# The pass on the low part goes last in a two-network MoE kernel's split products

### What is the reference?

```python
h = mab(inducing, x)                  # 32 x 128, softmax over all tokens
x = mab(x, h)                         # 12480 x 128, softmax over 32
h1 = x @ w_in1
y = np.maximum(0.01 * h1, h1) @ w_out1
h2 = y @ w_in2
out = (h2 * (1.0 / (1.0 + np.exp(-1.702 * h2)))) @ w_out2
```

### What was edited?

In the groups of three passes the pass `w_hi` x low part moves from the first place to the last, and the group's wait is split: one wait for the rounded part ahead of the first pass, one for the low part ahead of the third. For the first 21 tiles ScalarE writes `relu_hi` ahead of `leaky`, each with a signal of its own.

```diff
+                        pe.wait_ge(relu_hi_ready, t * TILES + f + 1)
+                        nc.tensor.matmul(y, w_tile(w_out1_lo, f), relu_hi[:, f % DEPTH, 0:n], start=(f == 0), stop=False)
+                        nc.tensor.matmul(y, w_tile(w_out1_hi, f), relu_hi[:, f % DEPTH, 0:n], start=False, stop=False)
                         pe.wait_ge(relu_split, t * TILES + f + 1)
-                        nc.tensor.matmul(y, w_tile(w_out1_hi, f), relu_lo[:, f % DEPTH, 0:n], start=(f == 0), stop=False)
-                        nc.tensor.matmul(y, w_tile(w_out1_lo, f), relu_hi[:, f % DEPTH, 0:n], start=False, stop=False)
-                        last = nc.tensor.matmul(y, w_tile(w_out1_hi, f), relu_hi[:, f % DEPTH, 0:n], start=False,
+                        last = nc.tensor.matmul(y, w_tile(w_out1_hi, f), relu_lo[:, f % DEPTH, 0:n], start=False,
                                                 stop=(f == TILES - 1))
...
-                        hi_first = t == CHUNKS - 1 and f == TILES - 1
...
-                        if hi_first:
-                            pe.wait_ge(gelu_ready, t * TILES + f + 1)
-                        else:
-                            pe.wait_ge(gelu_split, t * TILES + f + 1)
-                            nc.tensor.matmul(out, w_tile(w_out2_hi, f), gelu_lo[:, f % DEPTH, 0:n], start=(f == 0), stop=False)
-                        nc.tensor.matmul(out, w_tile(w_out2_lo, f), gelu_hi[:, f % DEPTH, 0:n], start=False, stop=False)
-                        last = nc.tensor.matmul(out, w_tile(w_out2_hi, f), gelu_hi[:, f % DEPTH, 0:n], start=False,
-                                                stop=(f == TILES - 1 and not hi_first))
-                        if hi_first:
-                            pe.wait_ge(gelu_split, t * TILES + f + 1)
-                            last = nc.tensor.matmul(out, w_tile(w_out2_hi, f), gelu_lo[:, f % DEPTH, 0:n], start=False, stop=True)
+                        pe.wait_ge(gelu_ready, t * TILES + f + 1)
+                        nc.tensor.matmul(out, w_tile(w_out2_lo, f), gelu_hi[:, f % DEPTH, 0:n], start=(f == 0), stop=False)
+                        nc.tensor.matmul(out, w_tile(w_out2_hi, f), gelu_hi[:, f % DEPTH, 0:n], start=False, stop=False)
+                        pe.wait_ge(gelu_split, t * TILES + f + 1)
+                        last = nc.tensor.matmul(out, w_tile(w_out2_hi, f), gelu_lo[:, f % DEPTH, 0:n], start=False,
+                                                stop=(f == TILES - 1))
...
                         if f == 0:
-                            pe.wait_ge(y_split, t + 1)
+                            pe.wait_ge(y_hi_ready, t + 1)
...
-                        nc.tensor.matmul(h2, w_tile(w_in2_hi, f), y_lo[:, t % 2, 0:width(t)], start=True, stop=False)
-                        nc.tensor.matmul(h2, w_tile(w_in2_lo, f), y_hi[:, t % 2, 0:width(t)], start=False, stop=False)
-                        nc.tensor.matmul(h2, w_tile(w_in2_hi, f), y_hi[:, t % 2, 0:width(t)], start=False,
+                        nc.tensor.matmul(h2, w_tile(w_in2_lo, f), y_hi[:, t % 2, 0:width(t)], start=True, stop=False)
+                        nc.tensor.matmul(h2, w_tile(w_in2_hi, f), y_hi[:, t % 2, 0:width(t)], start=False, stop=False)
+                        if f == 0:
+                            pe.wait_ge(y_split, t + 1)
+                        nc.tensor.matmul(h2, w_tile(w_in2_hi, f), y_lo[:, t % 2, 0:width(t)], start=False,
                                          stop=True).then_inc(h2_ready, 1)
...
                         if n < HI_BY_ACT:
-                            nc.scalar.activation(leaky[:, p % DEPTH, 0:w], h1, ACT.Prelu, alpha=SLOPE)
-                            nc.scalar.activation(relu_hi[:, p % DEPTH, 0:w], h1, ACT.Prelu, alpha=SLOPE).then_inc(relu_ready, 1)
+                            nc.scalar.activation(relu_hi[:, p % DEPTH, 0:w], h1, ACT.Prelu, alpha=SLOPE).then_inc(relu_hi_ready, 1)
+                            nc.scalar.activation(leaky[:, p % DEPTH, 0:w], h1, ACT.Prelu, alpha=SLOPE).then_inc(relu_ready, 1)
...
-                            dve.wait_ge(relu_hi_ready, n - HI_BY_ACT + 1)
+                            dve.wait_ge(relu_hi_ready, n + 1)
```

### What does the profiler show before the change?

How to read it: one execution, slowest core, us unless ns; L and a number is a source line. 1 busy time by engine, 2 the same in 40 slices (tenths; PEclk the granted TensorE clock), 3 DMA queues, 4 the chain that set the end, 5 groups by cost and what they waited for, 6 DMA issues and landing times.

```text
span 968.3 us, 12416 instructions
## 1 busy us (share of the span) xinstructions
PE 956.1 (99%) x4502; PEld 779.8 (81%) x4502; DVE 750.2 (77%) x1368; ACT 671.1 (69%) x1307; POOL 24.7 (3%) x43
## 2 busy tenths in 40 slices
PE   8999999999999999999999999999999999999998
PEld 6658787787888788888888888888888888888887
DVE  3679789787778877788777778777778777778764
ACT  4587666668676666867666766766766766776766
POOL 6400000000000000000000000000000000000000
PEclk9999999999999999999999999999999999999999
DMA  9200000000000000000000000000010000000000
GB/s 362 79 1 11 16 7 22 13 10 22 10 13 22 11 11 22 1 22 21 2 22 21 1 22 21 2 22 23 0 22 21 3 21 22 2 21 21 3 10 21
DMA packets 47675, 23.67 MB, mean 24 GB/s; under 512 B 43392, under 2 KB 47104, under 8 KB 47104
## 3 DMA queue, kind: packets, MB, share of 16 engines
q1 hardware_dynamic: 47184, 22.39, 8.2%
q10 hardware_dynamic: 432, 0.51, 0.2%
HBM read 10.60 MB, written 6.39 MB: 18 GB/s over the span
## 4 chain that ended last, share of the span: by engine, by line
PE 93%; ACT 3%; DMA 2%; DVE 2%; SPq 0%; issue 0%; DVEq 0%; ACTq 0%
PE ps L507 9%; PE ps L529 9%; PE ps L508 9%; PE ps L509 9%; PE ps L530 9%; PE ps L531 9%; PE ps L462 9%; PE ps L464 9%; PE ps L463 9%; PE ps L481 9%; DMA x_t<-x_transposed 2%; PE ps L342 1%; PE ps L426 1%; DVE relu_lo L804 1%; ACT leaky L612 1%; ACT relu_hi L613 0%
## 5 line engine op out<-in xcount | busy, mean ns | idle before, releaser
L633 ACT ACTIVATE gelu<-ps 128x500 f32<-128x500 f32 (+1 forms) x400 | 235.2, 588 | 264.9 <-PE ps L531 264.9
L815 DVE TENSOR_TENSOR gelu_lo<-gelu,gelu_hi 128x500 fp32r<-128x500 f32 (+1 forms) x400 | 271.3, 678 | 166.7 <-ACT gelu_hi L634 166.5
L804 DVE TENSOR_TENSOR relu_lo<-leaky,relu_hi 128x500 fp32r<-128x500 f32 (+1 forms) x400 | 271.2, 678 | 19.2 <-ACT relu_hi L613 6.2
L634 ACT ACTIVATE gelu_hi<-ps 128x500 fp32r<-128x500 f32 (+1 forms) x400 | 233.0, 582 | 0.0
L615 ACT ACTIVATE leaky<-ps 128x500 f32<-128x500 f32 (+1 forms) x379 | 225.6, 595 | 0.0
L462 PE MATMUL ps<-relu_lo,w_out_hi 128*128 128x500 f32 (+1 forms) x400 | 158.1, 395 | 2.5 <-DVE relu_lo L804 2.4
L802 DVE CAST relu_hi<-leaky 128x500 fp32r<-128x500 f32 (+1 forms) x379 | 155.7, 411 | 5.1 <-ACT leaky L615 5.1
L529 PE MATMUL ps<-y_lo,w_in_hi 128*128 128x500 f32 (+1 forms) x400 | 155.5, 389 | 0.9 <-ACT gelu_hi L634 0.8
L507 PE MATMUL ps<-gelu_lo,w_out_hi 128*128 128x500 f32 (+1 forms) x399 | 155.7, 390 | 0.0
L508 PE MATMUL ps<-gelu_hi,w_out_lo 128*128 128x500 f32 (+1 forms) x400 | 155.6, 389 | 0.0
L509 PE MATMUL ps<-gelu_hi,w_out_hi 128*128 128x500 f32 (+1 forms) x400 | 155.2, 388 | 0.0
(11 more groups left out here) (114 smaller groups left out, 583.0 us busy)
## 6 DMA issues: line engine op xcount, KB each, us to landing
x_t<-x_transposed SPq DMA_DIRECT2D x5, 960.0 KB, 15.3
a_stack<-hi_t SPq DMA_DIRECT2D x176, 15.6 KB, 1.8
a_stack<-lo_t SPq DMA_DIRECT2D x176, 15.6 KB, 1.8
w_out_sb<-w_out SPq DMA_DIRECT2D x2, 1024.0 KB, 12.6
w_in_sb<-w_in SPq DMA_DIRECT2D x2, 1024.0 KB, 13.6
out_chunks<-out_sb SPq DMA_DIRECT2D x3, 240.0 KB, 2.7
x_t<-x_transposed ACTq DMA_DIRECT2D x2, 240.0 KB, 4.2
x_t<-x_transposed SPq DMA_DIRECT2D x2, 240.0 KB, 4.0
```

The costliest lines, as they stand in the source:

```text
L804: nc.vector.tensor_tensor(relu_lo[:, p % DEPTH, 0:w], leaky[:, p % DEPTH, 0:w], relu_hi[:, p % DEPTH, 0:w].bitcast(fp32), ALU.subtract).th ...
L815: nc.vector.tensor_tensor(gelu_lo[:, f % DEPTH, 0:w], gelu[:, f % DEPTH, 0:w], gelu_hi[:, f % DEPTH, 0:w].bitcast(fp32), ALU.subtract).the ...
```

### How fast was the old version?

| | |
|---|---|
| time, median of 3 runs (lowest to highest) | 969.71 us (969.62 to 971.45) |
| the profiled execution's own time / its span | 970.53 us / 968.3 us |
| PE busy | 956.1 us, 99% of the span |
| PEld busy | 779.8 us, 81% |
| DVE busy | 750.2 us, 77% |
| ACT busy | 671.1 us, 69% |
| chain that ended last | PE 93%, ACT 3%, DMA 2%, DVE 2% |
| granted TensorE clock | 1.00 of full speed |

### What did the forecast say?

The prediction took TensorE to bound the kernel where the change acts; gains of 1.2, 0.2 and 0.1 us, with nothing for added waits, gave 969.7 - 1.5 = 968.2 us, range 966.6 to 970.0 us.

### Did it help?

The kernel needs nearly the same time, 0.14% more.

Over 22 runs of each, the changed kernel took 971.53 us (median, 970.92 to 973.41) and the kernel before 970.20 us (969.60 to 971.98). The ratio is 1.0014 with a 95% interval of 1.0008 to 1.0020: 0.8 to 1.9 us slower. The profiled execution took 971.02 us, its span is 968.9 us.

What follows compares the result with a forecast made beforehand.

Steps and rivals of the forecast that it cites:

- can therefore win only where TensorE stands still: Whole kernel: TensorE's matmuls stay as they are, so gains come only in three idle places, 1.5 us in all.
- The reason given: Steady stage: a step's ten matmuls start 2.26 us apart, one about every 0.226 us, with or without a wait before them.
- this term: TensorE's busy time, about 904 us for all 400 steps: matmuls, weight loads and shapes left as they are, no change counted.
- satisfied waits leave the spacing unchanged: About 824 added waits on TensorE: those already satisfied leave the spacing of starts as it is, counted as nothing.
- The danger that the prediction named: Added wait between passes delays the next weight load: 0.33 not 0.226 us, 824 times 0.10 us, 1052 us; slower: chance 0.06.
- The gain at the start: 45 to 75 us, 21 tiles with two ScalarE activations each: less TensorE waiting for the low part, counted as 1.2 us.
- each critical round: Loop at 45 to 75 us: two of three passes run before the low part is there, 0.45 us shorter per round.
- The two small gains: Stall after an activation table switch, 0.2 us back, and the end of the kernel, 0.1 us at most.
- The stall behind the change of activation tables: 0.8 us stall, placed before the second network's second product, for the gelu tile: earlier passes upstream may give back 0.2 us.
- The tail: End of the kernel: last tile already runs its high part first, so 0.1 us at most, in the tile before it.

### Why was the prediction wrong?

**The main cause.** The change made the kernel 1.33 us slower (971.53 against 970.20 us) because the new order of the passes makes TensorE, which has one stall of 0.8 us in the steady part and is otherwise busy there, start its matmuls on average 0.4 ns further apart: from the first matmul of the third chunk to that of the twenty-fifth 352 steps of ten matmuls took 804.98 us where they had taken 803.69, and the tail after them 66.94 where it had taken 66.67. With the new order alone, all waits as before, the same stretch took 804.97 us; with the added waits alone it took 803.69. When all rows that the matmuls stream were moved to start addresses that are alike (2048 bytes apart, not 2000), the distance of two starts, which had gone from 219 to 255 ns in a fixed pattern, stayed between 225 and 228 ns (all between 500 and 895 us), and both orders took the same to a nanosecond, 435.20 us over the last 12 full chunks, where they had differed by 0.72 us. So the loss is not in the low part's place as such: with rows 2000 bytes apart the distances depend on where the streamed rows start, and the new order has these rows follow each other in a way that costs more in sum. That is shown for this layout and the one with like starts; by what rule a succession of starts sets a distance is not.

**The step that failed.** The prediction said that the change leaves the ten matmuls, their weight loads and their shapes as they are, and "can therefore win only where TensorE stands still". It looked for gains and losses in idle time alone and put the change in TensorE's busy time at nothing. It was not nothing: the steady stretch grew by 1.29 us, of which its one stall accounts for 0.03. The reason given was that ten matmuls take 2.26 us, one about every 0.226 us, whether or not a wait stands between. To two decimals that could not show a loss of 3.7 ns a step, and a trace of the old order alone could not give the sum of the new one. But it held a warning: its distances were not uniform, 219 to 236 ns with a few of 254 or 255, in a pattern of four steps. With this term right, and the start still at the 1.2 us of the forecast, the time would have come out some 0.5 us above the kernel before (1.33 less the 0.83 that the start fell short), an estimate from these numbers.

**The waits.** That satisfied waits leave the spacing unchanged was right: with the added waits alone the kernel took 970.18 us, the kernel beside it 970.03. The danger that the prediction named, a weight load held back behind an added wait so that each of 824 costs 0.10 us, did not occur.

**The gain at the start.** It was forecast at 1.2 us and measured 0.37 us from the first matmul of the first product to that of the third chunk (0.46 us with the change made only there). The forecast let two of a tile's three passes run before its low part is there, and counted 0.45 us for each critical round. The mechanism was right, the size was not: TensorE's wait for the low part fell from 2.5 to 1.7 us, and by the twentieth tile TensorE was 0.92 us ahead, but ScalarE, busy for 26.6 of 30 us, only 0.46 us. At 73.69 us TensorE waited 0.43 us until ScalarE had read its first gelu tile out of a PSUM bank, and was left with ScalarE's lead. That is the 0.46 us of the kernel with the change at the start alone; the other 0.09 us went to the new order's wider spacing before the third chunk.

**The two small gains.** The stall behind the change of activation tables was forecast to shrink by 0.2 us and stayed (0.82 us before, 0.85 after). The matmul that waits there is one of the second network's first product (`w_in2`), for a PSUM bank that ScalarE has to read; the prediction placed it before the second product. The tail was forecast 0.1 us shorter and grew by 0.27 us; with the rows at like addresses the tail is 66.43 us in both orders, so that loss goes the way of the steady one.

**The sum.** Start, steady stretch and tail give -0.37 + 1.29 + 0.27 = +1.19 us from one profiled execution of each kernel, against +1.33 us between the medians (0.8 to 1.9 us with the interval).

**What stays open.** Which part of the address matters (the layout moved every streamed row at once, and with them tensors that no matmul streams; the starts are worked out from the tensors' sizes, as the traces hold no addresses), and why one succession of starts costs 219 ns and another 236.

### What carries over to other kernels?

Where one engine is busy all the time, a change that only reorders its instructions is not free: compare the distance of the same two instructions far apart in both traces, since a loss of 0.2% is in no idle column and hardly to be seen in the busy sums (956.1 and 957.9 us here). A gain at the start of a pipeline is worth at most what the engine that bounds that stage gains (here 0.46 us of ScalarE's, not TensorE's 0.92). To learn whether an order costs time by itself, compare it once more with the streamed rows at like start addresses, and in the traces: here that took the difference away, but it was no gain for the old order over the last 12 full chunks (434.64 us before, 435.20 after), and the times of whole runs spread over 10 us.

### What did the runs show of the hardware that was not expected?

- The distance between the starts of two 500-column matmuls on four-byte operands, at a granted clock of 1.00, went from 219 to 236 ns (apart from eleven of 254 or 255 in 395 us before the change, six after) with the place of the streamed rows in SBUF, in a pattern that repeats after two chunks to a nanosecond. With those rows 2048 bytes apart it was 225 to 228 ns in the same stretch. The time of the last 12 full chunks did not change when ScalarE's busy time was cut from 208.4 to 78.8 us of 300 and VectorE's from 237.6 to 101.2, nor with the order of the weights.
- With all streamed rows at like starts the distance had two levels: the seventh and the eighth chunk took 35.73 us each (160 matmuls, 220 to 226 ns apart, 223.3 in the mean) and from the twelfth chunk on each full one took 36.27 us (225 to 228, mean 226.7), in both orders. What switches it was not found. It may be behind the wide spread of those kernels' times: the thirteen full chunks from the twelfth on would take 6.9 us less at the shorter level, an estimate from these two figures.
- The Trainium skill, page "TensorE: Matmul & The Clock Gate", section "Back-to-back issue gap", gives the isolated gap of a warm matmul as N/2.4 + 2.5 ns, which for 500 columns would be 210.8 ns, an estimate from that page. The section adds that for many columns this counts too much for a stream of weight loads and matmuls. The traces here, of such a stream on four-byte operands, agree with neither: between 500 and 895 us the shortest distance was 219 ns and the mean 226.4, and the measurement decides.
- The Trainium skill, page "SBUF — State Buffer", section "Operand start alignment", asks that an operand start at a multiple of its element size and says that this is about legality, not speed. Every row here keeps that rule in both layouts. That the start matters for the speed of matmuls too is shown by the distances of this case, 219 to 255 ns with rows 2000 bytes apart and 225 to 228 with 2048, and by the two orders being equal only in the second layout.
